# Router features turned on chip, a shorter routing chain and an earlier weight split in a sparse-attention and mixture-of-experts kernel

### What does this kernel compute?

```python
scores = scale * np.matmul(q, k.transpose(0, 1, 3, 2))      # (4, 8, 576, 576), head_dim 64
kth = np.partition(scores, -32, axis=-1)[..., -32:-31]
scores = np.where(scores >= kth, scores, -1000000000.0)
attn = softmax(scores);  attn_out = attn @ v
x = attn_out.transpose(0, 2, 1, 3).reshape(2304, 512)
noisy = x @ w_gate + np.log1p(np.exp(x @ w_noise)) * noise  # 8 experts
top2, top2_w = the two largest of noisy, softmax over them
for e in range(8):                                          # w1: 512 x 1024, w2: 1024 x 512
    for k in range(2):
        mask = top2[:, k] == e
        out[mask] += top2_w[mask, k, None] * (np.maximum(x[mask] @ w1[e], 0.0) @ w2[e])
```

### What does the change do?

- Both halves of the kernel stand in one code block, and the buffers of the experts no longer overlap those of the first half by a block's end.
- Normalised rows are turned straight from SBUF, three groups of tiles for each pair of heads, and kept as xT; ScalarE copies them. The loads of xt are gone. The last pair of heads is normalised on VectorE in four groups (0 to 5, 6, 7, 8); most of its logits are made during the last four tiles, the rest after them.
- Running sums over tiles and over experts are made by one scan instruction each; prefix sums over rows are fp32r matmuls. Rounding to whole tiles is done by adding and subtracting a large number. Integer operations go.
- The table of rows is made first, by 36 fp32r matmuls 44 columns wide, which start when the first quarter of lane_hot is there. The table of weights follows in 36 fp32r matmuls 88 columns wide, behind the first tile's product with w1. The tables of experts are made on VectorE during the gather.
- ScalarE makes the high parts of the first expert's weights during routing, GpSimd the low parts; the one of w1 comes before the first gather, that of w2 after it.

```diff
+    turn_steps = {}
+    for pair in range(PAIRS - 1):
+        i, u = divmod(pair, 2)
+        steps_of = [(i + 1, s) for s in ((1, 3, 5), (10, 12, 14))[u]]
+        if pair == PAIRS - 3:
+            steps_of = [(LAST, s) for s in (8, 9, 10)]
+        if pair == PAIRS - 2:
+            steps_of = [(LAST, s) for s in (11, 12, 13)]
+        for n, step in enumerate(steps_of):
+            turn_steps[step] = (pair, n)
...
-        block = phase.enter_context(nc.Block())
+        block = ctx.enter_context(nc.Block())
...
-                    if u == 0 and i >= 2 and i % 2 == 0:
-                        b = i // 2 - 1
-                        for w in range(2):
-                            sp.wait_ge(x_out[w], 64 * i + 1)
-                        load_x(sp, ROUTED[b], ROUTED[b + 1], 0, D)
-                    if u == 0 and last:
-                        sp.wait_ge(x_out[0], 64 * ITERS + 1)
-                        sp.wait_ge(x_out[1], 64 * (ITERS - 1) + 1)
-                        load_x(sp, EARLY, T, 0, DONE)
...
+                    if last and u == 1:
+                        for h in range(2):
+                            sp.wait_ge(last_norm, 3 * h + 1)
+                            store_x(sp, pair, h)
...
                     pool.wait_ge(x_out[u], 64 * i + 1)
+                    pool.wait_ge(o_turned, 3 * (2 * i + u - 1))
...
+            pool.wait_ge(hi_ready, 1)
+            nc.gpsimd.tensor_tensor(weights(1, 0), raw1[:, :, :].rearrange("p c f -> p (c f)"), weights(0, 0),
+                                    ALU.subtract).then_inc(lo_ready[0], 1)
...
+            pool.wait_ge(slots_ready, 1)
+            for u in range(2):
+                pool.wait_ge(x_out[u], 64 * ITERS + 1)
+            pool.wait_ge(zero_out, 16 * (T + 1))
+            gather(0, 0)
+            gather(1, 1)
+            pool.wait_ge(hi_ready, 2)
+            nc.gpsimd.tensor_tensor(weights(3, 0), raw2[:, :, :].rearrange("p c n -> p (c n)"), weights(2, 0),
+                                    ALU.subtract).then_inc(lo_ready[1], 1)
...
+            def keep_x(pair, n):
+                at = xT[:, (pair // PAIRS_B) % 2, pair % PAIRS_B, :]
+                act.wait_ge(o_turned, 3 * pair + n + 1)
+                if n == 0:
+                    nc.scalar.activation(at[0:HD, 0:MID * P], ps_x[0:HD, 0:MID * P], ACT.Copy).then_inc(xT_copied, 1)
+                if n == 1:
+                    nc.scalar.activation(at[0:HD, MID * P:S], ps_x[0:HD, 0:HD], ACT.Copy).then_inc(xT_copied, 1)
+                    nc.scalar.activation(at[HD:P, 0:HD], ps_x[0:HD, HD:P], ACT.Copy).then_inc(xT_copied, 1)
+                if n == 2:
+                    nc.scalar.activation(at[HD:P, HD:S], ps_x[0:HD, 0:MID * P], ACT.Copy).then_inc(xT_copied, 1)
...
+            hi_weights(0, 0)
             act.wait_ge(gap_ready, 1)
             nc.scalar.activation(gap[:, :], gap[:, :], ACT.Exp).then_inc(gap_exp, 1)
+            hi_x(0)
+            relu(0)
+            hi_x(1)
+            act.wait_ge(plan_ready, 1)
+            act.wait_ge(routing_over, 1)
...
-                    if c == 6:
+                    if c == (5 if last else 6):
...
+            def last_rows(n, j0, j1):
+                dve.wait_ge(o_copied, QT * (PAIRS - 1) + j1)
+                nc.vector.tensor_scalar(o_rec[:, 1, j0:j1, 0], o_raw[:, 1, j0:j1, HD], 1e-9, None, ALU.add).then_inc(last_step, 1)
+                dve.wait_ge(last_step, 2 * n + 1)
+                nc.vector.reciprocal(o_rec[:, 1, j0:j1, 1], o_rec[:, 1, j0:j1, 0]).then_inc(last_step, 1)
+                dve.wait_ge(last_step, 2 * n + 2)
+                nc.vector.tensor_tensor(o_fin[:, 1, j0:j1, :], o_raw[:, 1, j0:j1, 0:HD],
+                                        o_rec[:, 1, j0:j1, 1:2].to_broadcast([P, j1 - j0, HD]), ALU.mult).then_inc(last_norm, 1)
...
+            last_rows(0, 0, 6)
+            last_rows(1, 6, 7)
+            last_rows(2, 7, 8)
+            dve.wait_ge(logits_done, len(spans))
+            nc.vector.tensor_copy(logit_sb[:, :, :], ps_h[:, 0, 0:T * 2 * E].rearrange("p (t e) -> p t e", t=T)).then_inc(part_ready, 1)
+            last_rows(3, 8, 9)
...
+            link(nc.vector.tensor_tensor(member[:, :, :].rearrange("p e t -> p t e"), hot[:, 0:T, :], hot[:, T:2 * T, :], ALU.add))
+            nc.vector.tensor_tensor_scan(so_far[:, :, :].rearrange("p e t -> p (e t)"), keep[:, :, :].rearrange("p e t -> p (e t)"),
+                                         member[:, :, :].rearrange("p e t -> p (e t)"), 0.0, ALU.mult, ALU.add).then_inc(member_ready, 1)
...
+            link(nc.vector.tensor_scalar(room[:, 0, :], count, 63.5, BIG, ALU.add, ALU.add))
+            link(nc.vector.tensor_scalar(room[:, 1, :], room[:, 0, :], BIG, float(P), ALU.subtract, ALU.max))
+            link(nc.vector.tensor_tensor_scan(start[:, 1:E], ones[:, 0:E - 1], room[:, 1, 0:E - 1], 0.0, ALU.mult, ALU.add))
+            link(nc.vector.tensor_tensor(place[:, :, :], ahead, start[:, :].unsqueeze(2).to_broadcast([P, E, T]), ALU.add))
...
-            while d < T:
-                link(nc.vector.tensor_tensor(run[:, 1 - w, d:T, :], run[:, w, d:T, :], run[:, w, 0:T - d, :], ALU.add))
-                link(nc.vector.tensor_copy(run[:, 1 - w, 0:d, :], run[:, w, 0:d, :]))
-                d, w = 2 * d, 1 - w
...
+            link(nc.vector.tensor_scalar(at_tile[:, :], slot_f[:, :], -63.5, BIG, ALU.add, ALU.add))
+            link(nc.vector.tensor_scalar(at_tile[:, :], at_tile[:, :], BIG, None, ALU.subtract))
+            nc.vector.tensor_tensor(at_lane[:, :], slot_f[:, :], at_tile[:, :], ALU.subtract)
+            link(nc.vector.tensor_tensor(tile_hot[:, :, :], iota_t[:, :].unsqueeze(1).to_broadcast([P, 2 * T, WIDE]),
+                                         at_tile[:, :].unsqueeze(2).to_broadcast([P, 2 * T, WIDE]), ALU.is_equal))
+            for c in range(2):
+                last = nc.vector.tensor_tensor(row_hot[:, c * T:(c + 1) * T, :], tile_hot[:, c * T:(c + 1) * T, :],
+                                               token[:, :].unsqueeze(2).to_broadcast([P, T, WIDE]), ALU.mult)
+            link(last)
+            QUARTER = T // 2
+            for k in range(4):
+                part = slice(k * QUARTER, (k + 1) * QUARTER)
+                nc.vector.tensor_tensor(lane_hot[:, part, :], iota_p[:, :].unsqueeze(1).to_broadcast([P, QUARTER, P]),
+                                        at_lane[:, part].unsqueeze(2).to_broadcast([P, QUARTER, P]), ALU.is_equal).then_inc(hot_ready, 1)
+            dve.wait_ge(gap_exp, 1)
+            link(nc.vector.tensor_scalar(weight[:, 1, :], gap[:, :], 1.0, 1e-9, ALU.add, ALU.add))
+            dve.wait_ge(table_done, 1)
...
+            nc.vector.tensor_scalar(table[:, :], ps_p[:, 0, 0:MAXT], -1.0, float(N), ALU.mult, ALU.add).then_inc(slots_ready, 1)
...
-                link(nc.vector.tensor_tensor(at_weight, iota_p[:, 0:MAXT].unsqueeze(1).to_broadcast([P, T, MAXT]),
-                                             part_f[:, 1, c, :].unsqueeze(2).to_broadcast([P, T, MAXT]), ALU.is_equal))
-                link(nc.vector.tensor_tensor(at_row, at_weight, token[:, :].unsqueeze(2).to_broadcast([P, T, MAXT]), ALU.mult))
-                link(nc.vector.tensor_tensor(at_weight, at_weight, weight[:, c, :].unsqueeze(2).to_broadcast([P, T, MAXT]), ALU.mult))
-            nc.vector.memset(picked[:, 0, 0:1], 0.0).then_inc(hot_ready, 1)
-            dve.wait_ge(table_done, 1)
...
-            lo_weights(0, 0)
             lo_x(0)
+            for c, part in enumerate((weight_hi, weight_lo)):
+                link(nc.vector.tensor_tensor(weight_hot[:, :, c * WIDE:(c + 1) * WIDE], tile_hot[:, :, :],
+                                             part[:, :, :].rearrange("p c t -> p (c t)").unsqueeze(2).to_broadcast([P, 2 * T, WIDE]),
+                                             ALU.mult))
+            nc.vector.memset(picked[:, 0, 0, 0:1], 0.0).then_inc(weights_hot, 1)
...
+            dve.wait_ge(weights_done, 1)
+            link(nc.vector.tensor_copy(etab_f[:, :], ps_p[:, 1, 0:MAXT]))
+            nc.vector.tensor_tensor(slot_weight[:, :], etab_f[:, :], ps_p[:, 1, WIDE:WIDE + MAXT], ALU.add).then_inc(routing_over, 1)
+            dve.wait_ge(routing_over, 1)
+            dve.wait_ge(plan_ready, 1)
+            for u in range(2):
+                dve.wait_ge(lo_ready[u], 1)
             steps(dve, step)
...
+            def turn_o(pair, n):
+                j0, j1 = GROUPS[n]
+                pe.wait_ge(norm_done, pair + 1)
+                pe.wait_ge(xT_copied, 4 * pair + COPIES[n])
+                for j in range(j0, j1):
+                    mm = nc.tensor.transpose(ps_x[0:HD, (j - j0) * P:(j - j0 + 1) * P], o_fin[:, pair % 2, j, :], ident[:, :])
+                mm.then_inc(o_turned, 1)
...
+                    if last and s in partial_at:
+                        if s == 14:
+                            pe.wait_ge(xT_copied, 4 * (PAIRS - 1))
+                        for n in partial_at[s]:
```

(240 more changed lines are left out.)

428 lines of the change are left out of this document (137 added, 291 removed).

### What did one profiled run look like?

The page is one execution under the profiler, slowest core; times in us unless marked ns, Lnnn a source line. Parts: engine busy times, 40 slices in busy tenths (PEclk is TensorE's granted clock), DMA queues, the critical chain, the costliest instruction groups (busy, mean ns, idle before and its releaser), DMA issues. The chain is left out here.

```text
span 1397.9 us, 19886 instructions
## 1 busy us (share of the span) xinstructions
PE 1218.6 (87%) x5832; PEld 1043.7 (75%) x5833; DVE 926.4 (66%) x1787; ACT 575.5 (41%) x1187; POOL 751.4 (54%) x598
## 2 busy tenths in 40 slices
PE   4999888889878998988896259999899999999997
PEld 3888777778767787877776257878787787778886
DVE  5999999999999999999991734243332414242221
ACT  3555555555555555555542024324241424242221
POOL 4877777777777778777860041243343424242231
PEclk9997666667665557567655559999999999999999
DMA  7401110131011310113001044151524343311110
GB/s 240 138 10 51 52 51 5 48 81 51 22 30 52 89 43 10 51 52 81 9 9 47 1 151 161 63 180 53 173 71 161 100 136 118 103 58 53 57 65 5
DMA packets 81070, 102.33 MB, mean 73 GB/s; under 512 B 47919, under 2 KB 49199, under 8 KB 81010
## 3 DMA queue, kind: packets, MB, share of 16 engines
q1 hardware_dynamic: 70082, 71.28, 16.9%
q0 software_dynamic: 10320, 30.16, 6.8%
q10 hardware_dynamic: 608, 0.15, 0.0%
HBM read 84.52 MB, written 20.71 MB: 75 GB/s over the span
## 5 line engine op out<-in xcount | busy, mean ns | idle before, releaser
L752 PE MATMUL ps_o<-vA,pT 128*128 128x65 f32 (+3 forms) x1600 | 327.6, 366 | 27.6 <-ACT pT L451 27.3
L752 PEld LDWEIGHTS ps_o<-vA,pT 128*128 128x128 f32 (+3 forms) x1600 | 288.6, 267 | 79.8 <-ACT pT L451 61.9
L387 POOL TENSOR_SCALAR probs<-scores,top 128x576 f32<-128x576 f32 x142 | 244.6, 1722 | 166.9 <-DVE top L533 114.3
L533 DVE MAX8 top<-work 128x8 f32<-128x576 f32 x432 | 305.5, 751 | 0.0
L527 DVE MATCH_REPLACE8 work<-top,work 128x576 f32<-128x576 f32 x288 | 212.2, 747 | 0.0
L391 POOL TENSOR_TENSOR probs<-probs,expd 128x576 f32<-128x576 f32 x142 | 199.7, 1407 | 11.9
L737 PE MATMUL ps_p<-ident,probs 128*128 128x128 f32 x576 | 140.2, 388 | 61.9 <-POOL probs L391 61.4
L877 POOL DMA_INDIRECT out<-y_sb,out_rows x43 | 43.6, 1014 | 228.9 <-DVE y_sb L997 220.1
L1028 PE MATMUL ps_h<-w1h,xh 128*128 x344 | 142.2, 413 | 24.8 <-DVE xl L972 24.8
L972 DVE TENSOR_TENSOR xl<-ps_x,xh 128x512 fp32r<-128x512 f32 x43 | 29.7, 690 | 199.5 <-ACT xh L922 199.5
L694 PE MATMUL ps_s<-kH,qS 128*128 128x288 f32 x320 | 148.3, 467 | 12.8 <-POOL kL L362 9.4
(11 more groups left out here) (147 smaller groups left out, 2090.9 us busy)
## 6 DMA issues: line engine op xcount, KB each, us to landing
raw<-w SPq DMA_DIRECT2D x16, 2048.0 KB
q_raw<-q_t SPq DMA_DIRECT2D x64, 144.0 KB, 3.0
k_raw<-k_t SPq DMA_DIRECT2D x64, 144.0 KB, 3.0
out<-zeros SPq DMA_DIRECT2D x18, 256.0 KB
vA<-v SPq DMA_DIRECT2D x32, 128.0 KB, 2.4
x_dram<-o_fin SPq DMA_DIRECT2D x31, 128.0 KB, 2.2
xt<-x_dram SPq DMA_DIRECT2D x2, 1024.0 KB, 6.1
xt<-x_dram SPq DMA_DIRECT2D x1, 1280.0 KB, 6.7
```

Source lines behind the costliest of these rows:

```text
L387: nc.gpsimd.tensor_scalar(probs[:, s % PRING, :], scores[:, s % RING, :], top[:, s % RING, ROUNDS - 1, 7:8], None, ALU.is_ge).then_inc(mas ...
L533: nc.vector.max(top[:, r, n + 1, :], work[:, a, :])\
L752: mm = nc.tensor.matmul(ps_o[a:z, 0:HD + 1], pT[0:rows, s % 2, c * P + a:c * P + z], vA[u][0:rows, h, c, :], start=(c == 0), stop=(c == KB))
```

### How fast was the old version?

| what | value |
|---|---|
| median of 3 runs | 1396.85 us (1396.62 to 1399.3) |
| the profiled execution | 1399.62 us, span 1397.9 us |
| PE busy | 1218.6 us, 87% |
| DVE busy | 926.4 us, 66% |
| POOL busy | 751.4 us, 54% |
| ACT busy | 575.5 us, 41% |
| DVE and PE busy in 300 to 500 us (attention) | 196.56 and 177.75 us, granted clock 0.63 |
| DVE and PE busy in 700 to 800 us | 65.01 and 59.00 us, granted clock 0.53 |
| DVE and PE busy in 1000 to 1200 us (experts) | 66.59 and 190.47 us, granted clock 0.98 |

### What was predicted before the run?

VectorE was taken to pace the attention loop, engines taking turns to bound the stretch up to the first expert tile, and PE the steady part. Minus 13.5, 26 and 7, plus 6, made about minus 40: 1358 us, range 1346 to 1371.

### What happened to the run time?

The edit saved 1.4% of the run time.

| | before | after |
|---|---|---|
| median of 4 runs | 1397.32 us (1396.62 to 1399.3) | 1378.35 us (1375.64 to 1382.89) |
| the profiled execution | 1399.62 us, span 1397.9 | 1375.64 us, span 1373.9 |
| PE, DVE, POOL, ACT busy | 1218.6, 926.4, 751.4, 575.5 us | 1191.1, 934.1, 765.7, 588.0 us |

The ratio is 0.9859, 95% interval 0.9836 to 0.9882: 19 us less, where 39 were forecast. The two profiled executions lie further apart than the medians: 24.0 us against 19.0.

The account below looks back on a forecast made before the run.

Parts of the forecast that it names:

- fits beside routing: Low splits of the first expert's weights on GpSimd: 10 us each, beside routing; the low split leaves the path, minus 7 or so.
- a slower VectorE beside GpSimd's splits: VectorE while GpSimd makes the low parts: named among the smaller risks, with no size given.
- The last attention tile: End of the attention loop, paced by VectorE: the loop should keep its time, last o_raw complete at 747.9 us.
- The table's tail behind the last one-hots: The table's matmuls, 15.66 us before: they overlap the one-hots but for some 2 us, within a joint minus 26.
- The stretch from the first product to the experts' steady part: Start of the expert part: the weight table now stands there, plus 6 us.
- From the last o_raw to routing: After the last attention tile: routing begins about 4.5 us later instead of 18, minus 13.5.
- VectorE's routing chain: From routing's start to the last quarter of one-hots: about 19 us instead of 31.4, within a joint minus 26.
- the expert part: The experts' steady part: begins near 812 us instead of 852.36, behind it PE is the bound as before.
- The feared cost of the turns in the attention loop: Attention loop: 45 stops of PE at about 1 us apiece give 45 us back, 1402 us; chance of slower 0.03.

### Why was the prediction wrong?

It forecast 1358 us (1346 to 1371); the median was 1378.35. The direction was right, the size half.

**The main cause: the split that was moved to GpSimd held VectorE up.** The low parts of the first expert's weights had been made on VectorE; the change gave them to GpSimd, beside routing. The prediction's sentence that GpSimd's split "fits beside routing" is the step that failed: it put at nothing what the split does to the VectorE instructions beside it. Its 10 us for the split were about right (8.83 measured), and GpSimd was idle. But VectorE's subtraction of gap (the difference of each row's two best router scores) waited to the end of the first split, 7.70 us instead of 0.19. The cast of the routing weights took 10.33 us; it stands in VectorE's order ahead of xl, the low part of the first tile's rows, without which the first expert product cannot start, and held xl up by some 7.4 us. With both splits taken off GpSimd, and their results left wrong, the kernel took 1363.51 us: 15 us less, inside the forecast's range and 5.5 above the 1358. With both back on VectorE, where they take 8.8 us ahead of xl, it took 1367.93. The prediction named "a slower VectorE beside GpSimd's splits" as a smaller risk and gave it no price.

**The trace of before had the evidence.** While VectorE subtracted w1h from raw (817.58 to 822.01), a copy of one column on GpSimd took 3.33 us, to 822.05, where its like takes 0.20. It is the same wait the other way round:

```profile
817.58 4.43 DVE L964 TENSOR_TENSOR w1l<-raw,w1h 128x4096 fp32r<-128x4096 f32 x1 [4.02 <-ACT w1h L916]
...
818.72 3.33 POOL L866 COPY out_rows<-table 128x1 uint32<-128x1 uint32 x1 [0.20 <-POOL prev L886]
...
827.26 0.20 POOL L855 COPY tile_rows<-table 128x1 uint32<-128x1 uint32 x1
```

Six more such copies, of 3.7 to 4.1 us, stand later in that trace, each ending with VectorE's split of an expert's w1.

That nothing of the kind stood out in attention, where VectorE and GpSimd ran together for 700 us, was no reassurance: its long VectorE instructions, MAX8 and MATCH_REPLACE8, have one tile as input. Those forms did not wait (a MAX8 of 576 columns took 0.75 us throughout), gap (two inputs in SBUF) and the cast did, and xl (one in PSUM, one in SBUF) did not: moved ahead of the cast, it took 0.69 us in the middle of the split. Short instructions of attention could wait too: in the run without splits on GpSimd, one addition to 9 columns took 1.43 us where its like takes 0.38, and ended at 495.18 with a GpSimd subtraction that ended at 495.15. The Trainium skill, in "SBUF — State Buffer", section "Who interferes with whom", says that VectorE and GpSimd share one pair of SBUF ports, which the one that issues first holds for a whole instruction, and that VectorE needs it for two SBUF inputs against a GpSimd instruction that reads SBUF, and for copies and casts in a two-port mode. The trace agrees with 7.70, 10.33 and 0.69 us, but for the order: by its recorded start the cast was 0.57 us ahead of the split that it waited for.

**Smaller terms.** The last attention tile ended 3.2 us late (751.1 instead of 747.9): the logits and turns put between the last tiles are PE work in order with them, at the lower clock (granted 0.50 from 736 to 752 us), and the last four copies of o_raw span 17.05 us instead of 14.11. The chain after, its columns start us, us, what:

```profile
740.82 0.21 PE ps_p L980
741.03 1.09 PE ps_h L942 x6
742.13 2.40 PE ps_o L1004 x10
744.53 0.99 PE ps_x L958 x4
745.52 0.85 PE ps_p L979 x4
746.38 0.21 PE ps_p L980
746.59 1.09 PE ps_h L942 x6
747.69 0.88 PE ps_s L958 x4
748.57 2.23 PE ps_o L1004 x10
```

Every piece of L942 and L958 there is new. This was read from the traces alone and not tried by itself. The table's tail behind the last one-hots was 4.1 us instead of 2. The stretch from the first product to the experts' steady part, where PE hardly waits, grew by 2.5 us instead of 6: the weight table in it took 4.20 us, with the clock at its higher level, where at the lower it took 7.91 in another run.

**What held.** From the last o_raw to routing 4.5 us, as forecast; VectorE's routing chain without the held-up gap 18.9 us, forecast 19; the expert part unchanged. The feared cost of the turns in the attention loop did not come: VectorE's last mask stood at 736.58 before and at 736.77 after, and PE had its wait for probabilities, 72.3 us, as slack. One execution tells this to some 3 us only: with the same instructions up to there, the last o_raw was complete at 751.08 in one run and at 748.00 in another, while its last four copies spanned 17.04 us there too.

### What carries over to other kernels?

Before moving a long elementwise instruction to an idle GpSimd, list the VectorE instructions that would run beside it and their inputs: here one with two SBUF inputs, and a cast, waited for the end of GpSimd's instruction, however small they were themselves. Price each such wait by up to the other engine's full length. In a trace, look for tiny instructions with long durations that end together with a neighbour's, since such a wait is counted as busy.

### What did the runs show of the hardware?

- A waiting VectorE instruction did not get in between GpSimd instructions that followed each other closely. The cast of 36 columns has its recorded start at 789.45, 0.57 us ahead of the second split's, while GpSimd still issued a gather, and it waited through split and memset to 799.78.
- A GpSimd memset, which reads nothing from SBUF, also held the cast: where no split ran, it took 1.56 us, beside the end of the gather's issue (0.56 us) and then to the memset's end.
- With the first product started 7.4 us sooner, PE then sat idle for 2.98 us, and the weight table behind it ran at the clock's lower level, 7.91 instead of 4.20 us: the whole gain was gone by the steady part. That the idle caused it is not shown, since with the splits back on VectorE the clock fell in the same table while PE was busy without a gap.
